# Output rows of an expert layer: scaling on ScalarE, adding on GpSimd, old rows fetched in another order, and weight transfers in 2 KB runs

## The diff under test

Four things change. (1) In the loop over tiles, ScalarE scales the product into `ysb` at the end of its step, and GpSimd adds `prev` and then scatters; VectorE no longer takes part, apart from the first two tiles and the last ones (`add_output`). (2) The old rows of the next tile are gathered at the end of GpSimd's step, after the scatter, and wait only for scatters of tiles of earlier experts (`W_FIRST`, the first tile of the expert, now at least 2); token indices are kept in a copy, `rows_y`. (3) The second product alternates between two banks, where only the last tile had one of its own; the semaphore `y_free` counts tiles that have left the banks. ScalarE's load of `meta_x` moves to a later place in its step. (4) The weight transfers are cut to runs of 2048 bytes.

```diff
@@ -272,7 +273,7 @@
         xT_ps = bk[0][:, :].rearrange("p (k c) -> p k c", k=KT)
         m1_ps = [bk[1][:, :], bk[2][:, :]]
         hT_ps = [bk[i][:, :].rearrange("p (k c) -> p k c", k=4) for i in (3, 4)]
-        y_ps, y_end_ps = bk[5][:, :], bk[6][:, :]
+        y_ps = [bk[5][:, :], bk[6][:, :]]
         gateT_ps = [bk[7], bk[6], bk[4]]
...
@@ -496,8 +499,8 @@
                 k = 2 * p + q
                 sp.dma_start(raw[:, k * QUARTER:(k + 1) * QUARTER],
-                             w_ex[bass.ds(e * 4 + k, 1), :, :].rearrange("o p n -> (o p) n")
-                             ).then_inc(ld_raw[p][q], 16)
+                             w_ex[bass.ds(e * 4 + k, 1), :, :].rearrange("o p n -> (o p) n"),
+                             max_dma_last_dim=2048).then_inc(ld_raw[p][q], 16)
...
@@ -651,32 +654,39 @@
                     in_offset=bass.IndirectOffsetOnAxis(ap=meta_x[:, s, 0:1].bitcast(U32), axis=0),
                     bounds_check=known - 1, oob_is_err=False).then_inc(got_x[s], 16)
-            def old_rows(s, count, free):
+            def old_rows(s, count, word):
                 alone(pool, ld_my[s], count * 16)
-                alone(pool, sent_y[1 - s], free)
-                rows = bass.IndirectOffsetOnAxis(ap=meta_y[:, s, 0:1].bitcast(U32), axis=0)
+                alone(pool, sent_y[s], count * 16 - 16)
+                pool.tensor_copy(rows_y[:, s, :], meta_y[:, s, :]).then_inc(taken[s], 1)
+                alone(pool, taken[s], count - 1 + s)
+                first = part_of(word, W_FIRST, 6)
+                alone(pool, sent_y[0], ((first + 1) >> 1) * 16)
+                alone(pool, sent_y[1], (first >> 1) * 16)
+                rows = bass.IndirectOffsetOnAxis(ap=rows_y[:, s, 0:1].bitcast(U32), axis=0)
                 pool.indirect_dma_start(out=prev[:, s, :], out_offset=None, in_=out[:, :], in_offset=rows,
                                         bounds_check=N - 1, oob_is_err=False).then_inc(got_prev[s], 16)
-            def send_rows(s, count):
-                alone(pool, y_done, count)
-                rows = bass.IndirectOffsetOnAxis(ap=meta_y[:, s, 0:1].bitcast(U32), axis=0)
+            def send_rows(s, made, count, meta=rows_y):
+                alone(pool, made, count)
+                rows = bass.IndirectOffsetOnAxis(ap=meta[:, s, 0:1].bitcast(U32), axis=0)
                 pool.indirect_dma_start(out=out[:, :], out_offset=rows, in_=ysb[:, s, :], in_offset=None,
                                         bounds_check=N - 1, oob_is_err=False).then_inc(sent_y[s], 16)
-            def step(i, s):
-                gather_x(1 - s, i + s + 2, 2 * i + s + 2)
-                old_rows(s, i + 1, (i + s) * 16)
-                send_rows(s, 2 * i + s + 1)
-            def old_rows_again(count, free):
-                alone(pool, got_prev[0], count * 16)
-                alone(pool, sent_y[1], free)
-                rows = bass.IndirectOffsetOnAxis(ap=meta_y[:, 0, 0:1].bitcast(U32), axis=0)
-                pool.indirect_dma_start(out=prev[:, 0, :], out_offset=None, in_=out[:, :], in_offset=rows,
-                                        bounds_check=N - 1, oob_is_err=False).then_inc(got_prev[0], 16)
+            def add_rows(i, s):
+                alone(pool, y_free, 2 * i + s + 2)
+                alone(pool, got_prev[s], i * 16)
+                pool.tensor_tensor(ysb[:, s, :], ysb[:, s, :], prev[:, s, :], ALU.add).then_inc(y_done, 1)
+            def step(i, s, gather=True):
+                word = word_of(pool, 2 * i + s + 1)
+                if gather:
+                    gather_x(1 - s, i + s + 2, 2 * i + s + 2)
+                add_rows(i, s)
+                send_rows(s, y_done, 2 * i + s + 1)
+                old_rows(1 - s, i + s + 1, word)
             gather_x(0, 1, 0, LEAD_CHUNKS * TOK)
...
@@ -690,7 +700,7 @@
             send_records(LAST)
             pool.wait_ge(ld_zero, 16 * (B - 1))
             alone(pool, ld_my[0], 16)
-            send_rows(0, 1)
+            send_rows(0, y_free, 2, meta_y)
             pool.wait_ge(x2_stored, 16 * NCH)
@@ -699,25 +709,24 @@
             gather_x(1, 2, 2)
             alone(pool, ld_my[1], 16)
             gather_x(0, 3, 3)
-            send_rows(1, 2)
+            send_rows(1, y_free, 3, meta_y)
             prior = entry(pool, T_PRIOR, 0, PAIR_LOW - 1, PAIR_HIGH - 1)
+            pool.sem_inc(y_done, 2)
+            pool.wait_ge(tab2_done, 1)
+            old_rows(0, 2, word_of(pool, 2))
+            pool.sem_inc(taken[1], 1)
             with pool.Fori(1, prior) as i:
                 for s in range(2):
                     step(i, s)
             step(prior, 0)
-            gather_x(0, prior + 3, 2 * prior + 3)
-            old_rows(1, prior + 1, (prior + 1) * 16)
-            alone(pool, sent_y[0], prior * 16 + 16)
-            old_rows(0, prior + 2, prior * 16)
-            send_rows(1, 2 * prior + 2)
+            step(prior, 1, False)
             with pool.If(entry(pool, T_TWO, 0, 0, 1)):
-                old_rows_again(pair, pair * 16)
-            send_rows(0, 2 * pair + 1)
+                old_rows(1, pair + 1, word_of(pool, 2 * pair + 1))
+            send_rows(0, y_free, 2 * pair + 2)
             with pool.If(entry(pool, T_TWO, 0, 0, 1)):
-                old_rows(1, pair + 1, pair * 16)
-                send_rows(1, 2 * pair + 2)
-            alone(pool, got_x[0], pair * 16 + 32)
+                send_rows(1, y_free, 2 * pair + 3)
+            alone(pool, got_x[0], pair * 16 + 16)
             alone(pool, got_x[1], pair * 16 + 16)
...
@@ -1024,21 +1033,21 @@
                                  k == 0, k == FT2 - 1)
                 return last
-            def expert_out(g, e, par, h_hi=lambda k: hT_hi[:, k, :], h_lo=lambda k: hT_lo[:, k, :], between=None):
+            def expert_out(g, s, e, par, h_hi=lambda k: hT_hi[:, k, :], h_lo=lambda k: hT_lo[:, k, :], between=None):
                 pe.wait_ge(w_lo_done[1], e * 2 + 2)
-                at_least(pe, y_done, g)
+                at_least(pe, y_free, g)
                 if between is None:
-                    expert_out_part(g, e, par, range(FT2), h_hi, h_lo).then_inc(m2_done, 1)
+                    expert_out_part(g, e, par, range(FT2), h_hi, h_lo, y_ps[s]).then_inc(m2_done, 1)
                 else:
-                    expert_out_part(g, e, par, range(FT2 // 2), h_hi, h_lo)
+                    expert_out_part(g, e, par, range(FT2 // 2), h_hi, h_lo, y_ps[s])
                     hidden_transpose(between)
-                    expert_out_part(g, e, par, range(FT2 // 2, FT2), h_hi, h_lo).then_inc(m2_done, 1)
+                    expert_out_part(g, e, par, range(FT2 // 2, FT2), h_hi, h_lo, y_ps[s]).then_inc(m2_done, 1)
             def step(i, s, this, after):
...
                 expert_in(2 * prior + 3, 1, *fourth)
                 hidden_transpose(2 * prior + 3)
             e, par = third
             pe.wait_ge(w_lo_done[1], e * 2 + 2)
+            pe.wait_ge(y_free, 2 * prior + 2)
             expert_out_part(2 * prior + 2, e, par, range(FT2), lambda k: hE_hi[:, k, :],
-                            lambda k: hE_lo[k // 4][:, k % 4, :], y_end_ps).then_inc(m2_done, 1)
+                            lambda k: hE_lo[k // 4][:, k % 4, :], y_ps[0]).then_inc(m2_done, 1)
             with pe.If(two):
                 e, par = fourth
                 pe.wait_ge(w_lo_done[1], e * 2 + 2)
-                pe.wait_ge(y_done, 2 * prior + 2)
+                pe.wait_ge(y_free, 2 * prior + 3)
                 expert_out_part(2 * prior + 3, e, par, range(FT2), lambda k: hT_hi[:, k, :],
-                                lambda k: hT_lo[:, k, :]).then_inc(m2_done, 1)
+                                lambda k: hT_lo[:, k, :], y_ps[1]).then_inc(m2_done, 1)
...
@@ -1321,29 +1330,39 @@
             def next_rows(i, s, word):
-                alone(act, sent_y[1 - s], (i + s) * 16)
+                alone(act, taken[1 - s], i)
                 load_rows(meta_y, 1 - s, word, ld_my[1 - s])
             def load_rows(dst, s, word, done):
                 act.dma_start(dst[:, s, :], lists[bass.ds(block_of(word) * P, P), :]).then_inc(done, 16)
-            def step(i, s, this, after, last=False):
+            def scale_output(i, s):
+                act.wait_ge(m2_done, 2 * i + s + 1)
+                alone(act, sent_y[s], i * 16)
+                alone(act, taken[s], i + s)
+                nc.scalar.activation(ysb[:, s, :], y_ps[s], ACT.Copy, scale=rows_y[:, s, 1:2].bitcast(F32)
+                                     ).then_inc(y_free, 1)
+            def step(i, s, last=False):
                 g = 2 * i + s
-                alone(act, got_x[s], i * 16 + 32)
-                load_rows(meta_x, s, word_of(act, g + 4), ld_mx[s])
                 split_joined(g)
                 if not last:
                     flatten(g + 1, 0)
+                after = word_of(act, g + 1)
                 split_weights(after, 0)
                 split_tile(g + 2, s)
                 if last:
```

(67 more changed lines are left out.)

## The program it belongs to

```python
x = retention(q, k, v)                  # (4, 8, 576, 64) -> (2304, 512)
h = x @ moe_w_in
x = softplus(h) @ moe_w_out             # 512 -> 2048 -> 512
logits = x @ w_gate + log1p(exp(x @ w_noise)) * noise      # 8 experts
top2, top2_w = two largest and their softmax
out = zeros((2304, 512))
for e in range(8):
    for k in range(2):
        mask = top2[:, k] == e
        h = maximum(x[mask] @ w1[e], 0)                    # 512 -> 1024
        out[mask] += top2_w[mask, k, None] * (h @ w2[e])   # 1024 -> 512
```

## Where the time went without the edit

| what | value |
|---|---|
| time, median of 3 runs | 994.82 us (992.89 to 995.64) |
| the profiled execution's own time | 1000.43 us |
| its span | 998.3 us |
| TensorE busy | 967.3 us (97%) |
| VectorE, ScalarE, GpSimd busy | 465.3, 460.3, 234.0 us |
| granted TensorE clock, whole execution | 0.991 |
| granted clock and TensorE busy, 760 to 800 us | 0.91, 33.32 of 40 us |
| the same, 680 to 720 us | 1.00, 39.77 of 40 us |
| a ScalarE pass over 128x512 (`hT_hi`, L1299) | 633 ns |
| a GpSimd product over 128x512 (L598) | 1111 ns |
| a GpSimd scatter of `ysb` (L665), `prev` gather to landing | 1437 ns, 3.9 us |
| weight loads `raw<-w_ex` | 32 of 1 MB, 5.3 us to landing |
| ScalarE's wait for `raw`, 640 us to the end | 0.7 us |

### Profiler output for the unedited kernel

The page is one execution under the profiler, slowest core; times in us unless marked ns, Lnnn a source line. Parts: engine busy times, 40 slices in busy tenths (PEclk is TensorE's granted clock), DMA queues, the critical chain, the costliest instruction groups (busy, mean ns, idle before and its releaser), DMA issues.

```text
span 998.3 us, 20857 instructions
## 1 busy us (share of the span) xinstructions
PE 967.3 (97%) x5550; PEld 825.5 (83%) x5551; DVE 465.3 (47%) x966; ACT 460.3 (46%) x727; POOL 234.0 (23%) x198
## 2 busy tenths in 40 slices
PE   9999999999999999999997999999997999999997
PEld 8889998998998998989875788887876877888886
DVE  3666632432433424446563433354475666343332
ACT  2237755555555555567531333353366455233321
POOL 4540000020110200200332233332323332333332
PEclk9999999999999999999999899999998999999999
DMA  8963450000000000053219455567478775444541
GB/s 303 299 221 127 148 179 1 1 32 1 1 32 0 0 32 0 23 200 127 86 32 265 86 116 118 122 148 226 129 219 276 226 215 140 101 108 108 121 93 51
DMA packets 128636, 117.60 MB, mean 118 GB/s; under 512 B 99645, under 2 KB 105149, under 8 KB 124480
## 3 DMA queue, kind: packets, MB, share of 16 engines
q1 hardware_dynamic: 105792, 88.52, 31.0%
q0 software_dynamic: 10992, 27.84, 9.5%
q10 hardware_dynamic: 11808, 0.68, 0.8%
HBM read 81.31 MB, written 20.37 MB: 102 GB/s over the span
## 4 chain that ended last, share of the span: by engine, by line
PE 87%; DMA 5%; issue 3%; DVE 2%; SPq 2%; DVEq 0%; ACT 0%; POOLq 0%; POOL 0%; ACTq 0%
PE bank L867 27%; PE bank L869 26%; PE bank L868 26%; PE bank L764 2%; PE bank L775 1%; PE bank L959 1%; DMA prev<-out,meta_y 1%; DMA out<-ysb,meta_y 1%; DMA turned_h<-flat 1%; SPq L555 1%; DMA kbuf<-kN 1%; PE bank L790 1%; PE bank L917 1%; PE bank L827 0%; PE bank L745 0%
## 5 line engine op out<-in xcount | busy, mean ns | idle before, releaser
L1299 ACT ACTIVATE hT_hi<-joined 128x512 fp32r<-128x512 f32 x76 | 48.1, 633 | 244.8 <-DVE joined L1917 243.0
L867 PE MATMUL bank<-ew,hT_hi 128*128 (+1 forms) x320 | 131.2, 410 | 14.7 <-DVE hT_lo L1922 14.7
L867 PE MATMUL bank<-ew,xgT_hi 128*128 (+1 forms) x328 | 130.2, 397 | 6.4 <-issue 4.0
L867 PE MATMUL bank<-xs_hi,mw 128*128 128x384 f32 x384 | 129.9, 338 | 0.0
L869 PE MATMUL bank<-xs_hi,mw 128*128 128x384 f32 x384 | 129.6, 337 | 0.0
L868 PE MATMUL bank<-xs_lo,mw 128*128 128x384 f32 x384 | 129.0, 336 | 0.0
L869 PE MATMUL bank<-ew,xgT_lo 128*128 (+1 forms) x328 | 127.9, 390 | 0.0
L868 PE MATMUL bank<-ew,xgT_hi 128*128 (+1 forms) x328 | 127.8, 390 | 0.0
L869 PE MATMUL bank<-ew,hT_lo 128*128 (+1 forms) x320 | 127.0, 397 | 0.0
L868 PE MATMUL bank<-ew,hT_hi 128*128 (+1 forms) x320 | 126.9, 397 | 0.0
L630 POOL DMA_INDIRECT lists<-rec,slot x36 | 35.6, 989 | 377.1 <-DVE slot L1596 368.0
(11 more groups left out here) (238 smaller groups left out, 1665.8 us busy)
## 6 DMA issues: line engine op xcount, KB each, us to landing
raw<-w_ex SPq DMA_DIRECT2D x32, 1024.0 KB, 5.3
stage<-w_ff SPq DMA_DIRECT2D x16, 512.0 KB, 3.4
out<-blank SPq DMA_DIRECT2D x3, 1536.0 KB, 11.3
x_rows<-x2sb SPq DMA_DIRECT2D x6, 768.0 KB, 4.1
kbuf<-kN SPq DMA_DIRECT2D x16, 256.0 KB, 4.5
vbuf<-vN SPq DMA_DIRECT2D x16, 256.0 KB, 5.3
qbuf<-qT SPq DMA_DIRECT2D x15, 256.0 KB, 4.9
kTd<-kT SPq DMA_DIRECT2D x9, 256.0 KB, 6.7
```

Of the source, the lines that this page charges most:

```text
L867: pe.matmul(o, a_hi, b_hi, start=first, stop=False)
L1299: nc.scalar.activation(hT_hi[:, 4 * h:4 * h + 4, :], joined[:, 4 * h:4 * h + 4, :], ACT.Relu).then_inc(hT_hi_done, 1)
```

## Expected

TensorE was taken as busy back to back, its 6.0 us wait for VectorE being the reachable term. Loop -5, clock -1 and end +2 made -4 us, from 994.8 to 990.8 us; predicted 991.0 us, between 986.5 and 995.5.

## Timing with the edit

Change in run time: +1.1%.

Two sets of runs, each against runs of the kernel before on the same chip:

| set | changed kernel, median | kernel before, median | ratio, 95% interval |
|---|---|---|---|
| first | 1006.05 us (1002.95 to 1007.93) | 995.23 us | 1.0110 [1.0079, 1.0141] |
| second | 1002.52 us (999.88 to 1007.33) | 997.77 us | 1.0055 [1.0025, 1.0084] |

A forecast was written before the change was run, and what follows sets the result against it.

The forecast's parts named there:

- the gain of 5 us in the loop: Expert stage: with VectorE's wait for `prev` and its add gone, joins start about 5.0 us earlier, saving TensorE some 5 us.
- 1 us of clock: Behind the expert-stage stall: the dip in granted clock (0.91 over 40 us) should shrink, gaining about 1 us.
- some 5 of the 6.0 us go: Expert stage: of TensorE's one 6.0 us wait for VectorE before a tile's first hidden half, some 5 us vanish.
- The end was seen, but as 2 us: Last step: ScalarE's scale ahead of the `hE_hi` split makes TensorE start its last tile some 2 us later.
- ScalarE and GpSimd as being off the path in the loop: Loop: splitting VectorE's add into ScalarE's scale and GpSimd's add is off TensorE's path, since ScalarE waits there for joins.
- The runs of 2 KB as nothing: Weight transfers: 2 KB runs move the same bytes, with 0.7 us of waiting at most, and were given no effect.
- The rival named: Stall absent in most executions or returning through transposes; only 2 to 3 us at the end left, 997.5 us; slower given 0.13.

## Review

### Why the prediction was wrong

The forecast was a gain of 4 us, to 991.0 us. The kernel became slower: 1006.05 us against 995.23 us in one set of runs (ratio 1.0110) and 1002.52 us against 997.77 us in another (1.0055). The main cause of the loss is the end of the kernel, which became 3.3 to 5.0 us longer and whose mending alone brings the ratio to 1.0001. The largest error of the forecast is another: the gain of 5 us in the loop, and 1 us of clock with it, did not come.

**The end was seen, but as 2 us (term mis-sized).** The forecast had TensorE starting its last tile some 2 us late, as ScalarE scales the last but one tile before it splits the hidden rows of the last. In the traces TensorE stood still 3.0 us, for this wait: `PE bank L876 <- DVE hE_lo L1734: 3.0, 1, 3.0`. The forecast added up the three operations to 1.8 us (in the trace 0.69, 0.63 and 0.65 us) and left out the gaps between them: 0.29 us from the end of the product to the scale, 0.58 us from the scale to the split, 0.19 us from the subtraction to TensorE. The larger miss is what follows the wait: in five of the seven traces with this wait the granted clock of the last tile fell below full speed (0.73 over 6.4 us in one), which lengthened the end by another 1.6 to 2.8 us. From the last matmul of the last but one product to the end of the span it is 11.3 us before, and 14.6 and 16.3 us in the two traces of the changed kernel: 3.3 to 5.0 us. A gather of the last old rows, issued after the add, was late as well; with ScalarE's order alone put right the ratio to the kernel before was still 1.0058 and the end 14.4 us, since these rows then bound the end. With both put right, the changed kernel took 999.04 us against 997.55 us, a ratio over all executions of 1.0001 [0.9975, 1.0027], where it had been 1.0055 [1.0025, 1.0084] (the quotients of the medians are 1.0015 and 1.0048). The loss goes with the length of the end in other versions too: the kernel before with only ScalarE's split made to wait has an end of 13.1 us and 1.0016; the changed kernel with VectorE adding 13.0 us and 1.0020; with the weight transfers put back to runs of 8 KB 16.3 us and 1.0068. With most of the weight bytes left out of both kernels they differ by 5.9 us, and the ends of the two traced executions by 6.1 us. The Trainium skill, in "TensorE: Matmul & The Clock Gate", "Part 1: The HAM clock gate", tells of a slower clock after idle time. The traces agree in part: the granted clock was 1.00 before the wait, and over the last tile 0.66 to 0.77 in five of them and still 1.00 in two, after the same 3.0 us.

**The gain of 5 us in the loop did not come (step failed: "some 5 of the 6.0 us go").** It was right that VectorE would no longer wait for old rows and that the wait for `hT_lo` would go. It was wrong that this frees TensorE. The old rows of a new expert still wait for the scatter of the last tile, 6.69 us (5.69 us before) while the weight transfers keep the DMA engines busy (DMA share 1.00 from 745 to 765 us), and GpSimd's gather of token rows now stands in the same queue behind that wait: it was issued 11.1 us behind the start of the scatter and not 1.3 us. TensorE waited 7.7 us for `xg` where it had waited 6.0 us for `hT_lo`. The forecast followed the wait to the engine that it left and not to the queue that it entered. That either order only trades one wait for the other was shown with VectorE adding and the end mended: token rows first, 6.2 us for `hT_lo` and none for `xg` (2.4 us and none in a second trace); joins ahead of the add, none for `hT_lo` and 15.5 us for `xg`; both together, VectorE waiting 39.0 us for old rows in 13 places and TensorE 13.7 us for VectorE, 1005.43 us. Leaving out most of the weight bytes halved the DMA share there and removed the long stalls from both kernels (the longest wait left for `xg` or `hT_lo` was 1.2 us), which is the evidence that they need the weight transfers beside them.

**The estimated 1 us from the clock did not come either.** With a longer stall at the same place the granted clock there was 0.87 over 40 us, below the 0.91 before.

**ScalarE and GpSimd as being off the path in the loop: right within the noise.** GpSimd's add took 1.45 us on average where VectorE's scale-and-add takes 0.75 us; the 0.92 us that pass from the end of either operation to the scatter are the same in both kernels. The Trainium skill, in "GPSIMD Engine Reference", "Performance versus the Vector engine", has GpSimd about twice as slow for an add of 2048 columns; at 512 columns 1.45 against 0.75 us agrees. What it costs the kernel does not show: VectorE adding instead gave 1.0020 with an end 3.3 us shorter, which accounts for the gain, and with the end mended the two adders stand at 1.0001 and 0.9994. A cost of 2 us or so would not be seen.

**The runs of 2 KB as nothing: right within the noise.** With VectorE adding and the end mended, 8 KB runs gave 0.9991 [0.9972, 1.0011] and 2 KB runs 0.9994 [0.9963, 1.0025].

**The rival named (loop gain absent, 2 to 3 us at the end, 997.5 us) had the right outcome in the loop, but not the reason that was seen.** It put the lost gain down to a stall that most executions lack, or to transposes late behind the smaller packets; in the trace the gather of token rows in GpSimd's queue came late. That the stall is smaller in many executions is not refuted: of two traces with the old loop, one with runs of 2 KB had 2.4 us at most for `hT_lo`, one with a late end 6.8 us in one piece. At the end it was too small by the gaps and the clock. Nothing in the forecast asked what stands behind the wait in GpSimd's queue.

**Open:** in the set with 1.0110 the loss is 11 us, beyond any end that was traced. The intervals of the two sets just overlap ([1.0079, 1.0141] and [1.0025, 1.0084]). That set has four executions of each kernel, and the kernel before's (992.89 to 995.86 us) lie in the lower part of the 25 of the other set (992.21 to 1003.10 us), so part of the difference may be the draw. Whether executions with several stalls in the loop make up the rest was not seen, as only one execution of a set has a trace. Two changed versions stray from the rule that the loss goes with the end: 1.0058 at 14.4 us and 1.0032 at 16.2 us, each 2 to 3 us off. No version was shown to beat the kernel before.

### What to carry to other kernels

When a wait is moved from one engine's queue to another's, list what stands behind it in the new queue, with the time by which TensorE needs it; a wait for one's own scatter does not get shorter by being waited for elsewhere. Step through the last tiles apart from the loop, as a pass that is hidden there may stand on the path at the end. Count a stall of TensorE there at more than its length, since the clock after it may be lower: here 3.0 us cost 3.3 to 6.1. And count the gaps between the engines of such a chain, here 0.2 to 0.6 us each, beside the operations.

### What the runs showed of the hardware

GpSimd's add and VectorE's operations hold each other up. Beside a VectorE subtraction with two operands the add took 3.31 us, where it took 1.3 to 1.5 us in most tiles, and VectorE's four copies behind it took 2.56 us and not 1.46. The changed kernel, VectorE; the add of GpSimd ran from 742.96 to 746.27 us:

```profile
742.84 2.29 DVE L1922 TENSOR_TENSOR ew<-raw,ew 128x2048 f32 x1
745.04 2.56 DVE L1933 COPY joined<-turned_h 128x512 uint16<-128x512 uint16 x4
```

It is so in ordinary tiles too: an add that starts first makes VectorE's two `hT_lo` operations last 2.25 us together, where the kernel before has 1.36 to 1.41 us for them. In the changed kernel this comes in most tiles, on the way to TensorE's operand, and no run shows that it cost time.

```profile
568.72 1.36 POOL L680 TENSOR_TENSOR ysb<-ysb,prev 128x512 f32<-128x512 f32 x1 [3.59 <-ACT ysb L1345]
568.99 2.25 DVE L1938 SCALAR_TENSOR_TENSOR hT_lo<-joined,hT_hi 128x512 fp32r<-128x512 f32 x2
```

The Trainium skill, "SBUF — State Buffer", "SBUF: two separate sides", tells of a port pair of these two engines that one holds for a whole instruction while the other blocks. The rows agree: the add's 3.31 us are about the subtraction's 2.29 us and 1 us of its own.

Issuing an indirect transfer from GpSimd took 1.0 to 1.3 us in most cases in the changed kernel. Where it began during VectorE's subtraction for the weights (128x2048, two operands, 2.29 us), it took up to 3.2 us and did not end before the subtraction: in the changed kernel 11 of 12 such issues ended 0.87 to 0.93 us behind the subtraction's end, one 1.5 us behind it. It is not the load on the DMA engines: with most of the weight bytes left out and a DMA share of 0.39 from 700 to 760 us, the same gap shows. The changed kernel with few bytes:

```profile
719.49 2.29 DVE L1922 TENSOR_TENSOR ew<-raw,ew 128x2048 f32 x1 [3.50 <-ACT ew L1328]
719.72 2.99 POOL L667 DMA_INDIRECT prev<-out,rows_y  x1 [2.61 <-DMA out<-ysb,rows_y]
```

Three of these transfers stand in GpSimd's step for each tile.
